# The first token tile's input product by halves of x, with the two short attention tiles run first

**Profiler page.** The page is one execution under the profiler, slowest core; times in us unless marked ns, Lnnn a source line. Parts: engine busy times, 40 slices in busy tenths (PEclk is TensorE's granted clock), DMA queues, the critical chain, the costliest instruction groups (busy, mean ns, idle before and its releaser), DMA issues.

```text
span 469.2 us, 7810 instructions
## 1 busy us (share of the span) xinstructions
PE 461.1 (98%) x2710; PEld 406.7 (87%) x2710; DVE 317.9 (68%) x710; ACT 271.7 (58%) x575; POOL 210.5 (45%) x292
## 2 busy tenths in 40 slices
PE   8999999999999999999999999999999999999997
PEld 6578888788888999999888888888999999999995
DVE  5887677787676799899666856674566455645542
ACT  5887788987786475535545354544554445444522
POOL 5437787799563364005552255234423442244200
PEclk9999999999999999999999999999999999999999
DMA  8994333433100200022220222022043220220003
GB/s 244 287 301 113 97 92 97 127 77 102 39 6 1 89 2 0 1 89 91 89 81 10 91 89 81 10 91 89 24 159 133 89 92 0 89 91 0 1 1 136
DMA packets 14753, 38.78 MB, mean 83 GB/s; under 512 B 1896, under 2 KB 1896, under 8 KB 14712
## 3 DMA queue, kind: packets, MB, share of 16 engines
q1 hardware_dynamic: 14552, 37.88, 26.1%
q10 hardware_dynamic: 160, 0.37, 0.3%
HBM read 35.10 MB, written 3.15 MB: 82 GB/s over the span
## 4 chain that ended last, share of the span: by engine, by line
PE 89%; ACT 4%; DVE 3%; issue 2%; DMA 1%; SPq 0%; POOL 0%; DVEq 0%; ACTq 0%; POOLq 0%
PE hidden_ps L1148 24%; PE hidden_ps L987 12%; PE even_ps L1171 9%; PE side_ps L1171 9%; PE odd_ps L1171 9%; PE even_ps L1025 6%; PE odd_ps L1025 6%; PE odd_ps L936 4%; PE odd_ps L970 4%; PE even_ps L920 2%; PE side_ps L999 2%; PE side_ps L920 1%; ACT probs L1247 1%; DMA q_raw<-q_t 1%; DVE solu L1708 1%
## 5 line engine op out<-in xcount | busy, mean ns | idle before, releaser
L882 POOL TENSOR_TENSOR wo_lo<-w_raw,wo_hi 128x512 fp32r<-128x512 f32 x32 | 41.4, 1313 | 168.9 <-ACT wo_hi L1424 168.9
L1436 ACT ACTIVATE act_hi<-mix_c 128x384 fp32r<-128x384 f32 x64 | 33.6, 525 | 98.1 <-DVE mix_c L1818 96.9
L710 POOL TENSOR_SCALAR probs<-probs,exp_inv 128x232 f32<-128x232 f32 (+1 forms) x88 | 41.5, 490 | 20.1 <-DVE exp_inv L1595 18.7
L1247 ACT ACTIVATE probs<-logits,low_logit 128x232 f32<-128x232 f32 (+1 forms) x96 | 44.3, 464 | 3.9 <-PE odd_ps L936 2.3
L1818 DVE TENSOR_TENSOR mix_u<-hidden_ps,mix_p 128x384 f32<-128x384 f32 x16 | 8.9, 558 | 51.1 <-PE hidden_ps L1148 51.1
L987 PE MATMUL hidden_ps<-w_in_hi,x_hi 128*128 128x512 f32 x96 | 41.4, 432 | 1.2 <-DVE x_lo L1698 1.1
L1823 DVE TENSOR_TENSOR act_lo<-mix_c,act_hi 128x384 fp32r<-128x384 f32 x64 | 35.6, 557 | 6.8 <-ACT mix_c L1437 6.0
L987 PE MATMUL hidden_ps<-w_in_hi,x_lo 128*128 128x512 f32 x96 | 37.8, 394 | 0.0
L987 PE MATMUL hidden_ps<-w_in_lo,x_hi 128*128 128x512 f32 x96 | 37.5, 391 | 0.0
L1437 ACT ACTIVATE mix_c<-mix_c 128x384 f32<-128x384 f32 x64 | 32.5, 508 | 0.0
L1789 DVE TENSOR_TENSOR sums_lo<-w_sums,wa_hi 128x1024 fp32r<-128x1024 f32 x16 | 19.6, 1226 | 15.3 <-ACT wa_hi L1414 15.2
(11 more groups left out here) (223 smaller groups left out, 1422.9 us busy)
## 6 DMA issues: line engine op xcount, KB each, us to landing
w_raw<-w SPq DMA_DIRECT2D x16, 1024.0 KB, 4.9
k_raw<-k_t SPq DMA_DIRECT2D x23, 232.0 KB, 3.9
v_sb<-v_win SPq DMA_DIRECT2D x10, 448.0 KB
out<-out_sb SPq DMA_DIRECT2D x12, 256.0 KB, 2.0
q_raw<-q_t SPq DMA_DIRECT2D x23, 128.0 KB, 4.1
w_in_raw<-w_in SPq DMA_DIRECT2D x4, 512.0 KB, 6.7
w_out_f<-w_out SPq DMA_DIRECT2D x4, 512.0 KB, 8.0
v_sb<-v_win SPq DMA_DIRECT2D x4, 128.0 KB
```

The lines of the kernel that those rows point to most:

```text
L710: last = nc.gpsimd.tensor_scalar(probs[p][:, e, 0:wide_of(t)], probs[p][:, e, 0:wide_of(t)], exp_inv[:, p, e:e + 1], 0.0, ALU.mult, ALU.add)
L882: nc.gpsimd.tensor_tensor(wo_lo[j % 2][:, c, :], w2_raw[j % 2][:, c, BANK:2 * BANK], wo_hi[j % 2][:, c, :].bitcast(F32), ALU.subtract).the ...
L1247: last = nc.scalar.activation(probs[p][:, e, 0:wide_of(t)], logits[b][:, e, 0:wide_of(t)], ACT.Exp, scale=-1.0, bias=low_logit[:, b, e:e + ...
L1436: nc.scalar.activation(act_hi[c][:, :], mix_c[c][:, :], ACT.Silu)
```

**Old kernel.**

| | before |
|---|---|
| time, median of 3 runs (lowest to highest) | 470.67 us (470.52 to 470.79) |
| the profiled execution's own time, its span | 470.97 us, 469.2 us |
| TensorE busy | 461.1 us, 98% of the span |
| VectorE, ScalarE, GpSimd busy | 317.9, 271.7, 210.5 us |
| share of the chain that ended last | TensorE 89%, ScalarE 4%, VectorE 3%, issue 2%, DMA 1% |
| granted TensorE clock | 0.999 of full speed |
| DMA, mean over the span | 83 GB/s; 244 to 301 GB/s in the first three of the 40 slices |

**Reference program.**

```python
# attention: B=2, H=8, S=768, D=64; a key is kept if it is one of the first 8 or among the last 96
scores = scale * np.matmul(q, k.transpose(0, 1, 3, 2)) + bias      # bias = -slope * distance
scores = np.where(keep, scores, -1e9)
a = softmax(scores)                                                # sum + 1e-9
x = np.matmul(a, v)                                                # -> [1536, 512]
# block 1: d_model 512, d_ff 1024
h = x @ w_in
solu = h * softmax(h)
x = (layer_norm(solu) * g_ln) @ w_out
# block 2: d_model 512, d_ff 2048
h = x @ w2_in
out = (h * sigmoid(h)) @ w2_out
```

**Patch.** Four things are changed together.

- x @ w_in of tile 0 runs by halves: blocks k = 0, 2 of x go to a bank of their own (`first_half_ps`), are split by themselves as soon as two of the four head pairs are through, and their products with the rounded weights are issued before the values of the last pair. Products with w_in's low part come later, in the order 0, 2, 1, 3.
- Tiles are taken in the order 0, 6, 1, 2, 3, 4, 5, 7, ... (`TILE_ORDER`), so both short tiles are in the opening steps, and mask(1, ·) uses the short tile's table; the wide tables are first wanted for the third tile.
- The second tile's scores use other banks, the zero products lie in a bank of `hidden_ps`, and four of nine such products in `first_steps` are gone. w_in's blocks are loaded in another order (0 before the keys of the second tile; then 2, 1, 3).
- Work is moved between engines: w_in block 0 is rounded by GpSimd instead of ScalarE, two of the second tile's normalisations go from ScalarE to GpSimd; in `step`, ScalarE's first `wp_high` comes later.

```diff
-    warm_ps = score_ps[3]
+    warm_ps = half_of(hidden_ps, 1)
+    first_half_ps = score_ps[0][:, 0:2 * P]
-    early_score_ps = [score_ps[0], score_ps[1], x_t_ps, score_ps[2], half_of(hidden_ps, 0), half_of(hidden_ps, 1),
-                      score_ps[0], score_ps[1]]
+    early_score_ps = [score_ps[0], score_ps[1], x_t_ps, score_ps[2], score_ps[3], score_ps[1], score_ps[2], score_ps[0]]
...
+    OPENING = range(0, TILES, TILES_PER_BATCH)
+    TILE_ORDER = [*OPENING, *(t for t in range(TILES) if t not in OPENING)]
     def opens(t):
-        return t % TILES_PER_BATCH == 0
+        return t < batches
...
-    ACT_NORMALISES = ((0, 1), (1, 0), (1, 1), (1, 2))
-    POOL_NORMALISES = ((0, 0), (0, 2), (0, 3), (1, 3))
-    ACT_WEIGHTS = (0, 2, 3)
-    POOL_WEIGHTS = (1,)
+    ACT_NORMALISES = ((0, 1), (1, 0))
+    POOL_NORMALISES = ((0, 0), (0, 2), (0, 3), (1, 1), (1, 2), (1, 3))
+    ACT_WEIGHTS = (2, 3)
+    POOL_WEIGHTS = (0, 1)
+    W_LOW_ORDER = (0, 2, 1, 3)
...
             load_raw(sp, 0, 1)
-            load_keys_queries(1)
             load_values(0)
             load_weight(0)
+            load_keys_queries(1)
+            load_weight(2)
             load_weight(1)
             load_values(1)
-            load_weight(2)
             load_weight(3)
...
             late_distances()
             normalise(0, 0)
-            late_table(0)
-            late_table(1)
+            split_in_high(0)
             normalise(0, 2)
             normalise(0, 3)
             split_in_high(1)
+            late_table(0)
+            late_table(1)
             late_table(2)
             late_table(3)
-            normalise(1, 3)
+            for p in range(1, PAIRS):
+                normalise(1, p)
...
+            def first_hidden_high(k):
+                pe.wait_ge(*((first_half_lo_done, 1) if k % 2 == 0 else (x_lo_done, 1)))
+                pe.wait_ge(*w_high(k))
+                for n in range(2):
+                    for x in (x_hi, x_lo):
+                        nc.tensor.matmul(hidden_ps[:, n * BANK:(n + 1) * BANK], x[:, k * P:(k + 1) * P],
+                                         w_in_hi[:, k, n * BANK:(n + 1) * BANK], start=(k == 0 and x is x_hi), stop=False)
+            def first_hidden_low(k):
+                pe.wait_ge(w_lo_done, W_LOW_ORDER.index(k) + 1)
+                for n in range(2):
+                    last = nc.tensor.matmul(hidden_ps[:, n * BANK:(n + 1) * BANK], x_hi[:, k * P:(k + 1) * P],
+                                            w_in_lo[:, k, n * BANK:(n + 1) * BANK], start=False, stop=(k == W_LOW_ORDER[-1]))
...
             def first_steps():
                 keep_warm(4)
+                turn_probs(0, 0)
                 scores(1, 0)
-                turn_probs(0, 0)
-                keep_warm(3)
                 turn_probs(0, 1)
                 values(0, 0)
                 keep_warm(1)
                 turn_probs(0, 2)
                 values(0, 1)
-                keep_warm(1)
                 turn_probs(0, 3)
                 values(0, 2)
+                first_hidden_high(0)
                 values(0, 3)
+                first_hidden_high(2)
                 scores(1, 1)
-                hidden(0, 0)
                 turn_probs(1, 0)
-                hidden(0, 1)
+                first_hidden_low(0)
+                first_hidden_high(1)
+                first_hidden_low(2)
                 turn_probs(1, 1)
-                hidden(0, 2)
+                first_hidden_high(3)
+                first_hidden_low(1)
                 scores(2, 0)
-                hidden(0, 3)
+                first_hidden_low(3)
                 values(1, 0)
                 turn_probs(1, 2)
                 scores(2, 1)
                 values(1, 1)
                 turn_probs(1, 3)
                 values(1, 2)
+                scores(3, 0)
                 values(1, 3)
-                scores(3, 0)
                 scores(3, 1)
...
             def step(i):                       # ScalarE
                 copy_probs_t(i, 0)
-                if i in WP_HIGH_FIRST:
-                    wp_high(WP_HIGH_FIRST[i])
                 square(i - 2)
...
                 copy_probs_t(i, 2)
+                if i in WP_HIGH_FIRST:
+                    wp_high(WP_HIGH_FIRST[i])
...
             def first_steps():                 # ScalarE
...
                 exps(1, 0)
-                split_w(0)
-                x_high(0)
+                first_x_high(0)
                 exps(1, 1)
+                split_w(2)
+                first_x_high(1)
                 early_normalise(1, 0)
-                split_w(2)
-                copy_probs_t(1, 0)
-                early_normalise(1, 1)
                 split_w(3)
                 exps(1, 2)
+                copy_probs_t(1, 0)
                 exps(1, 3)
                 copy_probs_t(1, 1)
-                early_normalise(1, 2)
...
             def first_steps():                 # VectorE
...
                 mask(1, 1)
+                first_x_low(0)
                 copy_probs_t(0, 3)
                 split_w(0)
-                x_low(0)
                 reciprocals(1, 0)
+                first_x_low(1)
+                mask(1, 2)
+                split_w(2)
+                mask(1, 3)
                 split_w(1)
-                split_w(2)
-                mask(1, 2)
-                mask(1, 3)
+                reciprocals(1, 1)
                 split_w(3)
-                reciprocals(1, 1)
                 mask(2, 0)
```

More of the change, by code:

```diff
@@ L352, in attention_then_two_blocks @@
     pv_done = sem("pv_done")
+    first_half_hi_done = sem("first_half_hi_done")
+    first_half_lo_done = sem("first_half_lo_done")
     x_hi_done = sem("x_hi_done")
@@ L446, in head_pair, with x_at, first_x, first_blocks @@
         return 2 * unit + half
+    def x_at(t, k):
+        if t == 0 and k % 2 == 0:
+            return first_half_ps[:, k // 2 * P:(k // 2 + 1) * P]
+        return x_t_ps[:, k * P:(k + 1) * P]
+    def first_x(half):
+        if half == 0:
+            return first_half_ps.rearrange("p (a n) -> p a n", a=2)
+        return x_t_ps.rearrange("p (a b n) -> p a b n", a=2, b=2)[:, :, 1, :]
+    def first_blocks(of, half):
+        return of[:, :].rearrange("p (a b n) -> p a b n", a=2, b=2)[:, :, half, :]
     def score_bank(t, p):
@@ L539, in attention_then_two_blocks @@
     w2_v = w2.rearrange("(j c) p n -> j p c n", c=2)
-    out_v = out.rearrange("(g t p) n -> g p t n", g=GROUPS, p=P)
+    out_v = out.rearrange("(t p) n -> t p n", p=P)
     wide_q_v = q_t.rearrange("(b t) d (h n) -> b t h d n", b=batches, h=HEADS)
@@ L557, in store_group @@
             sp.wait_ge(out_copied_odd if n % 2 else out_copied_even, g * GROUP_TILES // 2 + n // 2 + 1)
-            sp.dma_start(out_v[g][:, n, :], out_sb[g][:, n, :]).then_inc(out_stored, 16)
-    ACT_NORMALISES = ((0, 1), (1, 0), (1, 1), (1, 2))
-    POOL_NORMALISES = ((0, 0), (0, 2), (0, 3), (1, 3))
-    ACT_WEIGHTS = (0, 2, 3)
-    POOL_WEIGHTS = (1,)
+            sp.dma_start(out_v[TILE_ORDER[GROUP_TILES * g + n]], out_sb[g][:, n, :]).then_inc(out_stored, 16)
+    ACT_NORMALISES = ((0, 1), (1, 0))
[3 more added lines that the diff above has]
+    W_LOW_ORDER = (0, 2, 1, 3)
     def probs_ready(t, p):
@@ L586, in load_raw @@
         rows = slice(unit * DH, unit * DH + DH)
-        eng.dma_start(k_raw[t % 2][rows, :], k_v[t, unit]).then_inc(raw_loaded[t % 2], 16)
-        eng.dma_start(q_raw[t % 2][rows, :], q_v[t, unit]).then_inc(raw_loaded[t % 2], 16)
+        eng.dma_start(k_raw[t % 2][rows, :], k_v[TILE_ORDER[t], unit]).then_inc(raw_loaded[t % 2], 16)
+        eng.dma_start(q_raw[t % 2][rows, :], q_v[TILE_ORDER[t], unit]).then_inc(raw_loaded[t % 2], 16)
     with nc.Block() as block:
@@ L600, in load_keys_queries @@
                     rows = slice(unit * DH, unit * DH + DH)
-                    sp.dma_start(k_raw[t % 2][rows, :], k_v[t, unit]).then_inc(raw_loaded[t % 2], 16)
+                    sp.dma_start(k_raw[t % 2][rows, :], k_v[TILE_ORDER[t], unit]).then_inc(raw_loaded[t % 2], 16)
                 for unit in range(2):
                     rows = slice(unit * DH, unit * DH + DH)
-                    sp.dma_start(q_raw[t % 2][rows, :], q_v[t, unit]).then_inc(raw_loaded[t % 2], 16)
+                    sp.dma_start(q_raw[t % 2][rows, :], q_v[TILE_ORDER[t], unit]).then_inc(raw_loaded[t % 2], 16)
             def load_values(t):
@@ L611, in load_values @@
                     for rows in (slice(0, DH), slice(DH, P)):
-                        sp.dma_start(v_sb[t % 2][rows, 0, :], own_v[t][rows]).then_inc(v_loaded[t % 2], 16)
+                        sp.dma_start(v_sb[t % 2][rows, 0, :], own_v[TILE_ORDER[t]][rows]).then_inc(v_loaded[t % 2], 16)
                     return
                 for rows in (slice(0, VALUE_ROWS), slice(VALUE_ROWS, HALF_KEYS)):
-                    sp.dma_start(v_sb[t % 2][rows, :, :], v_v[t][rows]).then_inc(v_loaded[t % 2], 16)
```

(47 more changed lines are left out.)

**Predicted.** TensorE was taken to bound the kernel from step 2 on, and before that to wait and run products on zeros. Opening -3.2 us plus middle steps +0.7 gave -2.5 us: 468.2 us, range 466.5 to 469.9.

**Effect.** Change in run time: +0.68%.

The changed kernel takes 474.18 us (median of 4, 473.20 to 474.46) against 470.62: a ratio of 1.0068, 95% interval 1.0056 to 1.0079. It is 3.5 us slower; the forecast was 2.5 us faster. The profiled execution, the longest of the four, took 474.46 us, with a span of 472.7 us and a mean granted clock of 0.989; the shortest took 473.20 us at 0.992.

The account below looks back on a forecast made before the run.

Parts of the forecast that it names:

- the opening: Work before the steady steps: they begin at 28.5 to 30.5 us instead of 32.56, about 3.2 us earlier.
- GpSimd's tables: In the opening: eight wide table blocks at 16.5 to 21 us make TensorE wait near 20 us for the second transpose.
- the first half's products: In the opening: rounded-weight products of x @ w_in start near 15 us, filling part of TensorE's idle time.
- idle time of TensorE: In the opening: TensorE is idle for 1.8 us between 10 and 20 us, which the new products partly fill.
- the later steps: Six steps from 32.56 to 104.10 us: 72.2 us as full steps against 71.5, giving back 0.7 us.
- unfavourable case: Late tables hold transposes until 24 us, full steps with two w_out roundings stall half a microsecond each: 471.8 us; slower: 0.07.
- the later rounding of w_out: In the steps: ScalarE's later wp_high costs nothing that the forecast could see.

**Why the prediction was wrong.**

The main cause is the opening, which should have become 3.2 us shorter and did not: the steady steps begin at 34.35 us in the profiled execution, against 32.56 before. The second tile's keys and queries are loaded behind three other transfers and are first used at 12.34 us instead of 8.98; GpSimd's chain limits next. With that one load put first again the kernel took 472.2 us instead of 474.2. With the order of TensorE's first work and three products on zeros put back as well, and one normalisation moved ahead of GpSimd's tables, it took 471.0. A second loss of 1.7 us comes later, in the steps, from the tile order. Of the four parts of the change, the tile order alone gave 471.25 us against 470.64, and what was packed around it cost about 3 us more.

**That the second short tile and the halves would bring the opening from 32.56 to about 29.4 us: wrong by 5 us.** This is the step that failed. The forecast took the first 15 us as unchanged and put the first half's products near 15 us; they began at 17.79. It counted on the idle time before 17.40 us, and never asked what the new order of loads would push back. Two transfers of values and one block of w_in now go ahead of the second tile's keys and queries. SyncE issues them one after another, so the queries are issued 2.0 us later (5.68 us instead of 3.69). The other 1.4 us are lost on the way, in a stretch where the DMA engines are busy all the time (share 1.03 to 1.05 from 6 to 15 us). The queries land at 12.3 us. In TensorE's program the second tile's scores stand ahead of most of the first tile's work, and in the trace none of that work starts before them. The same single move made in the kernel before shows the price: the scores went from 8.98 to 12.44 us, and the kernel from 470.6 to 474.2 us. The Trainium skill, in "Trainium Kernel Development and Optimization", Key Constraints, says that transfers issued from different engines' queues all run on the same 16 DMA engines and interleave. The trace agrees as far as it goes: while the transfers of SyncE's queue were under way, the 16 engines were full, with a DMA share of 1.05 from 10 to 15 us.

The size of the opening's loss depends on the execution. With the same opening and only a later rounding moved, the traced execution had its queries 0.7 us earlier and began the steady steps at 32.58 us, as the kernel before does; the gain of 3.2 us was missing there too.

**That idle time of TensorE costs no more than itself: wrong, and not seen at all.** The forecast put the four products on zeros that were taken out at nothing, without a reason, and counted idle time only as room to be filled. In the changed kernel TensorE was idle for 1.18 and 1.59 us around one 0.44 us transpose. In the second of these stretches, at 11.5 us, the granted clock fell from 1.00 to 0.50 (2.4 to 1.2 GHz), and it stayed there until 21.5: a 512-column product took 0.63 us instead of 0.40. "TensorE: Matmul & The Clock Gate" of the Trainium skill, Part 1, describes the two levels and says that activity is what releases the lower one; the trace agrees with both levels and with a fall after TensorE had been idle. With eleven more products on zeros in the idle time, the same instructions took 9.5 us in place of 13.1, but the kernel took 475.8 us, since TensorE then waited 3.3 us for GpSimd. In the opening as it stands, the fall does cost time. In the execution with the queries 0.7 us earlier it came at about 13.2 us and not at 11.5, and the work from the second tile's scores to the steady steps took 20.9 us instead of 22.0. The kernel of 471.0 us points the same way: its seven executions with a mean granted clock of 0.999 or more took 470.30 to 471.06 us, its four with 0.996 took 471.77 to 472.22. That it was the missing products which let the clock fall is not shown: the kernel before has all nine and its clock fell too, once its keys came late; and the clock fell with early keys, where the second tile's scores stood behind a 2.02 us wait for GpSimd.

**That GpSimd's tables would make TensorE wait near 20 us, within the sum: the mechanism was right, its place was not.** The tables ran from 16.5 to 20.7 us, as forecast (16.5 to 21). In the changed kernel nobody waited for them: the second tile's next probabilities were ready at 21.5 us, and TensorE came to them at 25.3. They are the next limit. With the keys first, the second tile's scores ahead of the first transpose and three products on zeros put back, the clock of the traced execution was 1.00, and TensorE waited 1.4 us for the probabilities behind the tables; this kernel took 473.0 us. With one normalisation moved ahead of the tables as well, the wait went and the kernel took 471.0 us, the steady steps beginning at 30.54 us. That is the opening which the forecast had in mind: the first half's products began at 15.4 and 15.6 us in these two kernels, near the 15 of the forecast. But its steady steps begin no earlier than the 30.5 us of the tile order alone, so the product by halves and what came with it brought nothing that these runs show.

**That the later steps lose 0.7 us: half seen.** Seven steps took 85.23 us against 83.57, a loss of 1.66 us. Of it 0.64 us is what was forecast, a full step of 12.03 us in place of the old short tile's share. Of the rest 0.1 us is in step 2, and 0.9 in steps 6 to 8, each 0.3 us longer. In the step before each of them ScalarE rounds w_out twice on top of a full tile's exps; its exp of the hidden row comes late, then SoLU, then x_lo. In the changed kernel's timeline of VectorE and TensorE:

```profile
93.64 1.23 DVE L1758 CUSTOM_DVE_ANT_0 solu<-hidden_ps,expd 128x1024 f32<-128x1024 f32 x1 [0.66 <-ACT expd L1313]
94.78 0.69 DVE L1742 TENSOR_TENSOR x_lo<-odd_ps,x_hi 128x512 fp32r<-128x512 f32 x1
```

```profile
95.53 0.49 PE L1011 MATMUL hidden_ps<-w_in_hi,x_hi 128*128 128x512 f32 x1
```

x_lo ends at 95.47 us, and the first product of step 7 begins at 95.53, 0.67 us behind the step's first transpose; in step 2 it was 0.51. The kernel before had the same roundings, but a short tile beside them. With the tile order alone put into the kernel before, the three steps with two roundings took 12.5 us each and the seven steps lost 2.4 us in all, so the order is the cause. The forecast had full steps stalling under two roundings in its unfavourable case only, at half a microsecond each.

**That the later rounding of w_out costs nothing: right.** With it put back alone, three steps took 12.5 us instead of 12.32; over the seven steps the move saves about 0.5 us.

**The sum.** Forecast: -3.2 in the opening, +0.7 in the steps. Measured: +1.8 and +1.7, together the 3.5 us between the two profiles. The unfavourable case that the forecast named, tables started late and stalled full steps, gave 471.8 us; it had both mechanisms, without the late keys and the clock. It lies near the 472.2 us of the kernel with the keys loaded first, but that kernel's trace has the halved clock and no wait for the tables, so the nearness is in part luck.

Two things stay open. With the keys first and TensorE's old first order put back, the executions spread from 471.9 to 475.0 us, where the kernel before spreads by 1.5 us, and their mean granted clocks do not sort them (472.01 and 473.82 us both had 0.996); and the same block of w_in, issued at the same time, landed by 15.4 us in one kernel and at 17.95 us in another. The traces do not show why.

**What to carry to other kernels.**

When a transfer is moved ahead in a queue that is issued one by one, and where the DMA engines are full, find which one it pushes back, and what stands behind that one's consumer in its engine's in-order program; here one line cost 3.5 us. Idle time in a pipeline's fill can cost more than itself, because the clock may fall behind it; price it at the lower clock too, and then ask which engine limits next before counting the gain. A short tile in the middle can be the slack that other work leans on: moving it to the front gained 2.1 us there and gave 2.4 us back in the seven steps that followed.

**What the runs showed of the hardware.**

- The clock fell to 0.50 during the second of two idle stretches, 1.18 and 1.59 us with 0.44 us of work between them, and came back at about 21.5 us, after unbroken work at the lower level from 12.3 us on. With the same opening and idle stretches of 1.31 and 1.20 us it fell at about 13.2 us, when TensorE was at work again. With one stretch of 2.02 us (to 10.98 us) it fell at about 11.3. In the kernel before, with an idle stretch of 0.92 us there, it stayed at 1.00.
- What a clock at half speed costs in the fill depends on what else limits. In the kernel before with late keys it was down from about 14 to 17 us, and the steady steps came 3.65 us late, 0.2 us more than the keys. In the changed kernel's opening, a fall 1.7 us earlier went with 1.1 us more from the same first product to the steady steps.
- GpSimd's eight table blocks (128x232) took 4.13 us in the changed kernel, 4.88 us with the keys first and TensorE's old first order, and 5.10 us with eleven more products on zeros, the same eight instructions each time. VectorE's subtraction of a 128x1024 block took 1.19 to 1.43 us within the changed kernel, the longest while GpSimd worked. That the two engines slow each other was not isolated.
